# Grams in 64x64 quarters and a reordered first block in a delta-rule kernel with two MLPs

**Trace summary.** How to read it: one execution, slowest core, us unless ns; L and a number is a source line. 1 busy time by engine, 2 the same in 40 slices (tenths; PEclk the granted TensorE clock), 3 DMA queues, 4 the chain that set the end, 5 groups by cost and what they waited for, 6 DMA issues and landing times.

```text
span 1033.3 us, 21927 instructions
## 1 busy us (share of the span) xinstructions
PE 991.9 (96%) x8922; PEld 796.5 (77%) x8922; DVE 671.4 (65%) x1588; ACT 454.8 (44%) x678; POOL 68.0 (7%) x36
## 2 busy tenths in 40 slices
PE   5488999899999999999999999999999999999998
PEld 4375778687788878688878778878778888888887
DVE  7976799565588655678754669853659764444433
ACT  5144665653453543364543355353354354323422
POOL 6022000350000020000020000020000000000000
PEclk9699999999999999999999999999999999999999
DMA  9016577567565655765654856555756565476662
GB/s 292 29 28 208 205 262 258 202 234 229 172 195 152 191 157 132 235 183 169 189 155 125 255 154 195 163 164 146 192 156 196 165 177 156 134 223 193 194 191 70
DMA packets 79554, 184.06 MB, mean 178 GB/s; under 512 B 9056, under 2 KB 26464, under 8 KB 79456
## 3 DMA queue, kind: packets, MB, share of 16 engines
q1 hardware_dynamic: 79456, 182.68, 58.1%
HBM read 152.76 MB, written 29.88 MB: 177 GB/s over the span
## 4 chain that ended last, share of the span: by engine, by line
PE 83%; DVE 11%; ACT 3%; issue 2%; DMA 0%; ACTq 0%; DVEq 0%; SPq 0%
PE y_ps L1102 35%; PE h_ps L1086 34%; PE slot L937 4%; PE slot L1046 3%; DVE lanes L765 1%; PE slot L1015 1%; DVE inv_lane L771 1%; PE slot L999 1%; PE slot L1025 1%; DVE g_sb L843 1%; ACT w_hl L617 1%; PE slot L990 1%; DVE u_sb L802 1%; DVE w_hl L830 1%; DVE g_lo L857 1%
## 5 line engine op out<-in xcount | busy, mean ns | idle before, releaser
L1102 PE MATMUL y_ps<-g_hi,w_hl 128*128 128x512 f32 x1152 | 366.1, 399 | 0.5 <-DVE g_lo L857 0.5
L1086 PE MATMUL h_ps<-x_hi,w_hl 128*128 128x512 f32 x1152 | 360.0, 396 | 4.5 <-DVE g_sb L848 1.9
L1086 PEld LDWEIGHTS h_ps<-x_hi,w_hl 128*128 128x128 f32 x1152 | 211.9, 188 | 58.3 <-issue 16.5
L631 ACT CAST g_hi<-g_sb 128x512 fp32r<-128x512 f32 x192 | 119.2, 621 | 307.0 <-DVE g_sb L843 159.2
L1102 PEld LDWEIGHTS y_ps<-g_hi,w_hl 128*128 128x128 f32 x1152 | 210.4, 188 | 50.9 <-issue 6.0
L1102 PE MATMUL y_ps<-g_lo,w_hl 128*128 128x512 f32 x576 | 225.4, 391 | 0.0
L1086 PE MATMUL h_ps<-x_lo,w_hl 128*128 128x512 f32 x576 | 222.0, 392 | 0.0
L857 DVE TENSOR_TENSOR g_lo<-g_sb,g_hi 128x512 fp32r<-128x512 f32 x192 | 133.3, 694 | 84.8 <-ACT g_hi L631 84.0
L848 DVE TENSOR_TENSOR g_sb<-h_ps,e_sb 128x512 f32<-128x512 f32 x96 | 66.0, 688 | 98.6 <-ACT e_sb L626 97.6
L1102 PEld LDWEIGHTS y_ps<-g_lo,w_hl 128*128 128x128 f32 x576 | 108.2, 188 | 23.9
L1086 PEld LDWEIGHTS h_ps<-x_lo,w_hl 128*128 128x128 f32 x576 | 108.2, 188 | 23.0
(11 more groups left out here) (109 smaller groups left out, 755.8 us busy)
## 6 DMA issues: line engine op xcount, KB each, us to landing
w_hl<-w_parts SPq DMA_DIRECT2D x320, 384.0 KB, 3.2
w_parts<-w_hl SPq DMA_DIRECT2D x32, 768.0 KB, 4.9
w_raw<-w_in SPq DMA_DIRECT2D x32, 192.0 KB, 2.4
w_raw<-w_out SPq DMA_DIRECT2D x32, 192.0 KB, 2.8
k_sb<-k_tok SPq DMA_DIRECT2D x6, 768.0 KB, 6.7
kq_t<-q_t SPq DMA_DIRECT2D x12, 384.0 KB, 6.6
v_sb<-v_tok SPq DMA_DIRECT2D x6, 768.0 KB, 7.8
y_out<-out_sb SPq DMA_DIRECT2D x18, 256.0 KB, 3.9
```

The lines of the kernel that those rows point to most:

```text
L631: nc.scalar.copy(g_hi[:, g_buffer(s), :], g_sb[:]).then_inc(g_hi_ready, 1)
L1086: last = nc.tensor.matmul(h_ps[s % 2][:], w_hl[:, 0, ring, w, c * P:(c + 1) * P], x[:, m, c, :], start=(c, n) == order[0], stop=(c, n) == ...
L1102: last = nc.tensor.matmul(y_ps[c][:], w_hl[:, 1, ring, w, cols], g[:, g_buffer(s), :], start=f == 0 and n == 0, stop=f == FC - 1 and n == 2)
```

**Old kernel.**

| what | value |
|---|---|
| time, median of 3 runs | 1036.84 us (1036.8 to 1036.84) |
| profiled execution: its own time | 1035.33 us |
| its span in the trace | 1033.3 us |
| PE (TensorE matmul) busy | 991.9 us, 96% |
| PEld (weight load, overlaps PE) busy | 796.5 us, 77% |
| DVE (VectorE) busy | 671.4 us, 65% |
| ACT (ScalarE) busy | 454.8 us, 44% |
| POOL (GpSimd) busy | 68.0 us, 7% |
| chain that ended last | PE 83%, DVE 11%, ACT 3%, issue 2% |

**Task.**

```python
for t in range(S):
    kt, vt, bt = k_n[:, :, t], v[:, :, t], beta[:, :, t, None]
    y[:, :, t] = np.einsum('bhd,bhde->bhe', q[:, :, t], state)
    v_old = np.einsum('bhde,bhd->bhe', state, kt)
    state = state + bt[:, :, :, None] * np.einsum('bhd,bhe->bhde', kt, vt - v_old)
...
x = _moe_ref(x=x, **moe_kwargs)       # h = x @ w_in; ELU; @ w_out
return _moe2_ref(x=x, **moe2_kwargs)  # h = x @ w_in; h * sigmoid(1.702 h); @ w_out
```

**Patch.**

- The block of the own-keys grams that lies in the upper left (keys 0 to 63 by keys 0 to 63) is written to partitions 64 to 127, columns 0 to 63. Each gram of a head is issued as three products of 64x64 weights: `first` (64 weights by 192 columns), `second` (64 by 2x64) and `own` (64 by 64); in the first block 128, 64 and 64 columns for keys by keys, and queries as before. The mask, the sources of the inverse and the clearing (three copies in place of four) follow that layout.
- `state` is computed for two batches in a bank, two stages in place of four.
- In the first block the sum of squares for the next keys (`sums`) moves from before `gramQ` 0 to behind the first sweep, `reciprocals` to behind the last one, and other `gramQ` evictions are spread anew. The state updates are taken by VectorE after the first `g_lo`, and the next keys (`keys`, 1) after the first `g_sb`; TensorE waits for those updates before its first second product.
- One filler product (`keep_busy(1)`) follows each second half of a solve or sweep of the first block, but for the last solve.
- The first stages of a block wait for the last user of their own bank, not for all reads of the block before.

```diff
-    groups += [[("yT", 0), ("yT", 1)], [("yT", 2), ("yT", 3), ("state", 0)], [("state", 1), ("state", 2), ("state", 3)]]
+    groups += [[("yT", 0), ("yT", 1)], [("yT", 2), ("yT", 3), ("state", 0)], [("state", 1)]]
...
-    read += [("solve", (0, first)), ("solve", (0, second)), ("sums", 1), ("gramQ", 0)]
-    for r, now in (1, (1, 2)), (2, (3,)), (3, (4, 5, 6, 7)):
+    read += [("solve", (0, first)), ("solve", (0, second)), ("gramQ", 0)]
+    for r, now in (1, (1,)), (2, (2, 3)), (3, (4, 5, 6, 7)):
         read += [("sweep", (r, first)), ("sweep", (r, second)), ("solve", (r, first)), ("solve", (r, second))]
-        read += [("gramQ", j) for j in now]
-        if r == 2:
-            read += [("reciprocals", 1)]
-    read += ends
+        read += [("sums", 1)] * (r == 1) + [("reciprocals", 1)] * (r == 3) + [("gramQ", j) for j in now]
+    read += outputs
...
+def own_block(n):
+
+    rows, cols = SUB * n + HALF * (n < SUBS // 2), SUB * n
+    return slice(rows, rows + SUB), slice(cols, cols + SUB)
...
-            before = slots.before[n]
-            uses = [slots.read(x) for x in [*sources, *([] if before is None else [slots.slots[before]])]]
+            before, uses = slots.before[n], []
+            if before is not None:
+                uses = [(slots.slots[before], it)]
+            elif it:
+                last = [x for x, b in zip(table(it - 1).slots, table(it - 1).banks) if b == slots.banks[n]][-1]
+                uses = [(last, it - 1)]
...
-                    nc.scalar.copy(gq[rows, :, 0, rows],
-                                   zero[rows, :].unsqueeze(2).to_broadcast([SUB, HEADS, SUB])).then_inc(diag_cleared, 1)
+                    if i == 0:
+                        nc.scalar.copy(gq[first, :, 0, second], gq[third, :, 0, second]).then_inc(diag_cleared, 1)
+                    else:
+                        act.wait_ge(diag_cleared, it * CLEARS + 1)
+                        nc.scalar.copy(gq[third, :, 0, second if i == 1 else third],
+                                       zero[third, :].unsqueeze(2).to_broadcast([SUB, HEADS, SUB])).then_inc(diag_cleared, 1)
...
-                    pv = filled(dve, "state", i, it)[:, 0:PAIRS_B * D].rearrange("p (a e) -> p a e", e=D)
+                    pv = filled(dve, "state", i, it)[:, 0:2 * PAIRS_B * D].rearrange("p (a e) -> p a e", e=D)
...
+                    if (s, it) == (0, 0):
+                        norms("keys", 1)
...
                                             ALU.subtract).then_inc(g_lo_ready, 1)
...
+                    if (s, it) == (0, 0):
+                        for stage, i in FIRST_STATES:
+                            attention(stage, i, 0)
...
-            norms("keys", 1)
             layers(0, 2)
...
-                    for half in range(2):
-                        rows = slice(HALF * half, HALF * half + HALF)
-                        last = nc.tensor.matmul(banks[half][:, a * 2 * P:(a + 1) * 2 * P], kq_t[rows, p, 0, :],
-                                                kq_t[rows, p, :, :].rearrange("p a t -> p (a t)"), start=True, stop=True)
-                        if a == 1:
-                            last.then_inc(slot_filled, 1)
+                    for part in ("first", "second", "own"):
+                        for half in range(2):
+                            rows, ps = slice(HALF * half, HALF * half + HALF), banks[half][:, a * 2 * P:(a + 1) * 2 * P]
+                            flat = kq_t[rows, p, :, :].rearrange("p a t -> p (a t)")
+                            if part == "first":
+                                nc.tensor.matmul(ps[0:HALF, HALF:2 * P], kq_t[rows, p, 0, 0:HALF], flat[:, HALF:2 * P],
+                                                 start=True, stop=True)
+                            if part == "second":
+                                nc.tensor.matmul(ps[HALF:P, :].rearrange("p (a t) -> p a t", a=2)[:, :, HALF:P],
+                                                 kq_t[rows, p, 0, HALF:P], kq_t[rows, p, :, HALF:P], start=True, stop=True)
+                            if part == "own":
+                                last = nc.tensor.matmul(ps[HALF:P, 0:HALF], kq_t[rows, p, 0, 0:HALF], flat[:, 0:HALF],
+                                                        start=True, stop=True)
+                                if a == 1:
+                                    last.then_inc(slot_filled, 1)
...
+                if (s, it) == (0, 0):
+                    for stage, i in FIRST_STATES:
+                        emptied(pe, stage, i, 0)
...
+                if stage in ("solve", "sweep") and i[1] == HALVES[1] and (stage, i[0]) != ("solve", SUBS - 1):
+                    keep_busy(1)
```

More of the change, by code:

```diff
@@ L35 @@
 CREDIT = 1
-CONSTS_POOL, CONSTS_DVE = 11, 3
+CONSTS_POOL, CONSTS_DVE = 13, 3
 BANKS = 3
+CLEARS = 3
 FRONT = (FC, STEPS - 2)
@@ L88, in make_schedule @@
     at[FC] = [("resid", b) for b in range(RESID_BEFORE + 1, B)]
-    for n in range(SUBS):
+    for n in range(CLEARS):
         at[8 + n].append(("clear", n))
@@ L122, in make_first_block @@
     first, second = HALVES
-    ends = [("yT", b) for b in ALL] + [("state", b) for b in ALL]
+    outputs, states = [("yT", b) for b in ALL], [("state", n) for n in range(len(HALVES))]
     read = keys + [("source", (n, part)) for part in range(2) for n in range(SUBS)]
-    read += [("lanes", n) for n in range(3)] + [("clear", n) for n in range(SUBS)]
+    read += [("lanes", n) for n in range(3)] + [("clear", n) for n in range(CLEARS)]
     read += [("columns", r) for r in column_groups(23)] + [("inverse", n) for n in range(2)] + [("place", n) for n in range(SUBS)]
-    read += [("solve", (0, first)), ("solve", (0, second)), ("sums", 1), ("gramQ", 0)]
-    for r, now in (1, (1, 2)), (2, (3,)), (3, (4, 5, 6, 7)):
+    read += [("solve", (0, first)), ("solve", (0, second)), ("gramQ", 0)]
+    for r, now in (1, (1,)), (2, (2, 3)), (3, (4, 5, 6, 7)):
         read += [("sweep", (r, first)), ("sweep", (r, second)), ("solve", (r, first)), ("solve", (r, second))]
-        read += [("gramQ", j) for j in now]
-        if r == 2:
-            read += [("reciprocals", 1)]
-    read += ends
+        read += [("sums", 1)] * (r == 1) + [("reciprocals", 1)] * (r == 3) + [("gramQ", j) for j in now]
+    read += outputs
     filled = keys + [("gramQ", j) for j in range(4)] + [("solve", (0, first)), ("solve", (0, second))]
@@ L140, in make_first_block @@
             filled += [("gramQ", 2 * r), ("gramQ", 2 * r + 1)]
-    return read, filled + ends
-FIRST_STAGES, FIRST_FILLS = make_first_block()
+    return read, states, filled + outputs + states
+FIRST_STAGES, FIRST_STATES, FIRST_FILLS = make_first_block()
 FIRST_EMPTIED_BY = {**EMPTIED_BY, "gramK": "dve", "gramQ": "dve"}
@@ L180, in first_banks @@
         else:
-            banks.append((4, 0, 1, 2, 3, 4, 0, 1)[late])
+            banks.append((4, 0, 1, 2, 3, 4)[late])
             late += 1
@@ L187 @@
 TABLE = SlotTable(EMPTIED_BY, SLOTS, [n % BANKS for n in range(len(SLOTS))], STAGES)
-FIRST_TABLE = SlotTable(FIRST_EMPTIED_BY, FIRST_FILLS, first_banks(FIRST_FILLS), FIRST_STAGES)
+FIRST_TABLE = SlotTable(FIRST_EMPTIED_BY, FIRST_FILLS, first_banks(FIRST_FILLS), FIRST_STAGES + FIRST_STATES)
 def table(it):
@@ L389, in take @@
             n = slots.of[stage, i]
-            before = slots.before[n]
-            uses = [slots.read(x) for x in [*sources, *([] if before is None else [slots.slots[before]])]]
+            before, uses = slots.before[n], []
[4 more added lines that the diff above has]
+                uses = [(last, it - 1)]
+            counts = [(*table(n).read(x), n) for x, n in [*uses, *((x, it) for x in sources)]]
             for who in ("act", "dve"):
-                own = [count for reader, count in uses if reader == who]
+                own = [read_before(who, n) + count for reader, count, n in counts if reader == who]
                 if own:
-                    pe.wait_ge(slot_read[who], read_before(who, it) + max(own))
-                elif before is None:
-                    since(pe, slot_read[who], read_before(who, it))
+                    pe.wait_ge(slot_read[who], max(own))
             return bank[slots.banks[n]]
@@ L513, in _ @@
                                     pattern=[[1, P]], channel_multiplier=-1).then_inc(consts_pool, 1)
-            nc.gpsimd.affine_select(out=mask[:, 0, :], in_=mask[:, 0, :], compare_op=ALU.is_gt, fill=0.0, base=0,
-                                    pattern=[[-1, P]], channel_multiplier=1).then_inc(consts_pool, 1)
             nc.gpsimd.affine_select(out=mask[:, 1, :], in_=mask[:, 1, :], compare_op=ALU.is_gt, fill=0.0, base=0,
                                     pattern=[[1, P]], channel_multiplier=-1).then_inc(consts_pool, 1)
-            by_block = mask[:, 0, :].rearrange("p (i j) -> p i j", j=SUB)
+            by_block = mask[:, 0, :].rearrange("p (a i j) -> p a i j", a=2, j=SUB)
```

(51 more changed lines are left out.)

**Outcome.** Run time went down by 0.75%.

The changed kernel takes 1029.04 us (median, 1028.07 to 1029.59) where the kernel before took 1036.82 in runs beside it: a ratio of 0.9925, 95% interval 0.9911 to 0.994, so 6 to 9 us less. The profiled execution took 1029.59 us, with a span of 1027.9 us.

What follows compares the result with a forecast made beforehand. TensorE was taken to bound the kernel from the second block on. 1036.8 less 5 (grams) less 3.5 (first g) plus 0.5 (first key grams, fillers) gave about 1029 us, range 1022 to 1039.

Steps and rivals of the forecast that it cites:

- TensorE as the bound: From the second block on TensorE sets the pace, busy 199.72 us of every 200; what leaves its queue leaves the time.
- Corners overlap, and columns set the price: Grams: four corners work at once, a quarter fewer columns; rival: row-sharing corners do not overlap, 1050 us; slower 0.17.
- gram term: Grams on TensorE: a pair falls from 1.06 to near 0.9 us, taken as 0.13 us, about 5 us over 40.
- First key grams: First block: their instructions triple and six added filler products can be in the way, together about 0.5 us back.
- The first g: First block: keys and states move behind it, so it can start near 76 us, not 80.33; counted as 3.5 us.
- Sums and fillers: First block: the sum only changes place, perhaps nothing; six fillers can be in the way, within the 0.5 us back.
- states and clears: Merged states and the three clears act on engines with slack: nothing.

Runs made afterwards that it cites:

- the quarters alone: The kernel before with only the grams as three products, and the mask, sources and clears that follow; first block's order as before: 1030.21 us against 1036.19.
- the new order of the first block alone: The changed kernel with grams, mask, sources and clears as before; merged states, keys behind the first g and six fillers stay: 1033.90 us against 1036.19.
- 128 instructions: The changed kernel with the first block's key grams as two products (128 weights by 128 columns, then 64 by 64) in place of three: 1040.94 us.

**Why the prediction was right, with two terms off.**

**Main cause.** TensorE is busy nearly all the time from the second block on, and a pair of grams (one issue for two pairs of heads) takes less of its queue: 1.06 us before and 0.83 us after, 40 times. With the quarters alone the kernel took 1030.21 us against 1036.19, a ratio of 0.9937, so they are some 6 of the 8 us; the new order of the first block alone gave 1033.90 us, some 2.3 us less. That the sum of 1029 us met the median of 1029.04 us to a tenth is luck: the gain of the pairs was put 4.4 us too low, and 1.3 us of TensorE's waits for VectorE, 1.6 us in the first key grams and 1.6 us of a long VectorE instruction behind the first g took it back.

**TensorE as the bound: right.** It was busy 199.72 of every 200 us before and 199.47 after, at a granted clock of 1.00 (2.4 GHz).

**Corners overlap, and columns set the price: right.** The prediction feared that corners that share rows would wait for each other: 320 columns for 256, and 0.4 us more a pair. (The three products stream 384 columns through one half of the rows; the 320 left out `own`.) They do not wait. With all four corners in use and 256 columns in each, 512 to a half of the rows, a pair took 1.02 us, where 256 to a half had taken 1.06; with 192 in each corner, 0.83 us. The Trainium skill, "TensorEngine Tiling (Array Packing)", section Key Properties, says that different tiles can execute in parallel, and these three times agree.

**Size of the gram term: mis-sized, and given back in part.** The prediction priced the 24 short products of a pair at 28 ns each plus 0.2 us, and so took 0.13 us a pair, 5 us in all. The pair gained 0.24 us, some 9.4 us over 40. It goes with the columns: of an overhead on top of the stream at most some 0.06 us shows (an estimate, 0.83 less three quarters of 1.02). But with quarters alone TensorE waited 1.3 us longer for VectorE to empty a bank (2.7 against 1.4 us of idle time): when pairs come faster, an eviction further down ends last. And the first key grams, which run ahead of everything, took 7.36 us from the first eviction to the end of the eighth where 5.77 stood. So 9.4 - 1.3 - 1.6 is 6.5 us, against 6.0 measured between medians.

**First key grams: under-priced.** The prediction put these grams, issued in three products as well, and the six filler products at 0.5 us back. The grams alone cost 1.6 us, because TensorE stopped once for 1.7 us with no engine to wait for, near the end of 192 instructions where 64 stood. In other traces with three products it lasts 1.4 to 1.7 us; in those with the products as before that stretch has no such wait. With 128 instructions it left these grams, and new stops of 0.7 to 1.5 us came up once a block in code that was not edited. Each of the nine stops in all these traces ends 2.3 to 2.6 us after a transfer on a DMA queue that carries instructions (21.33 after 18.75 us in the changed kernel). That points to a wait for program code, and so does the move with the number of instructions; but no run varied the transfers by themselves, so it stays inferred.

**The first g: right on its place, incomplete on what follows.** The prediction let the first activation (`g`) start near 76 us, since the next keys and the states move behind it, and counted 3.5 us for that, 3 with the 0.5 given back. With the new order alone the first g started at 76.11 us (80.33 before), but the second at 83.37 (84.63 before): the keys, a long `g_lo` and the states now lie between them, and 1.3 of the 4.2 us were left in that trace. Between medians the new order gave 1.6 to 3.5 us. In the changed kernel the first g started at 79.21 only, since the first MLP product came 3.4 us later than in the trace of before (75.76 for 72.37): 0.9 us ahead of the first eviction, 1.6 in the key grams, 0.3 up to the first solve and 0.7 among the solves and sweeps, where the fillers are. Some of the 0.9 us is spread between executions: in another trace with the old order of the first block (the grams as 256 columns a corner) `norm_eps` took 2.00 us where 0.69 stood, and the first eviction came at 15.29 us where 14.77 stood. The two spans differ by 5.4 us and the medians by 7.8; the profiled execution of before, 1035.33 us, was 1.5 us faster than its median.

**What the prediction did not see: VectorE behind GpSimd.** The moved keys bring the first `g_lo` to where GpSimd splits weights, and it took 2.3 us where 0.69 stood. With two moves of GpSimd's work, its clearing of `state` and that split, the `g_lo` took 0.69 us again and the kernel 1025.79 us, 3.2 us less than the changed kernel. In the two traces the second g comes 4.1 us earlier: 1.6 with the `g_lo`, 1.3 with the clearing, and 1.1 with filler products of TensorE that ran at full clock there and at half of it in the changed kernel, which no run ties to GpSimd. The Trainium skill, "SBUF — State Buffer", section Who interferes with whom, says that a VectorE instruction with two SBUF inputs contends with a GpSimd instruction that reads SBUF, and that the one that comes second waits for the whole of the other. The trace agrees: the split began at 81.37 us and the `g_lo` at 81.48, and the `g_lo` ended at 83.80 us, 0.55 us after the split.

**Sums and fillers as forecast; states and clears not separated.** The sum of squares only changed place; it was on the chain before (52.20 us) and after (58.87 us). The merged states and the three clears were forecast at nothing, and no run has them alone. The fillers were expected to be in the way: without them the stretch from the first solve to the first MLP product was 0.7 us shorter in the trace, but the time, 1028.13 us, can't be told from that of the changed kernel.

**What to carry to other kernels.**

When products have 64 rows of contraction and at most 64 outputs in a useful block, count the columns that each corner of the array streams: leaving out a useless 64x64 block was worth a quarter of the columns and 0.24 of 1.06 us, at three times the instructions. Keep products of one tile shape together: two shapes in turns cost 0.68 us a turn here, where the narrow shape alone took 0.94 us for four turns. Look at the second use of what was moved earlier, not only the first: here 1.3 of 4.2 us were left one step on. When an instruction is moved to another place, look at what GpSimd does there: an unchanged `g_lo` took 1.6 us more.

**What the runs showed of the hardware that was not expected.**

- Alternating 64x128 and 64x64 products hardly overlapped: 2.7 us for 32 instructions, where 48 of 64x64 alone took 0.94 us. The Trainium skill, "TensorEngine Tiling (Array Packing)", section Key Properties, says that a change of tiling mode drains TensorE; this agrees, though here the 64x64 product also overwrote a part of the other's output, and no run told the two apart.
- A VectorE `tensor_scalar` on 32 columns, whose input was ready, lasted 0.69, 0.98 or 1.84 to 2.3 us: until the end of one GpSimd memset or of the next.
- TensorE stopped for 0.7 to 1.7 us with no engine to wait for, at places that moved when the number of instructions ahead of them changed: an edit that acts in the first 30 us of the span brought 5.9 us of such stops into the blocks behind it. All nine stops end 2.3 to 2.6 us after a transfer on a DMA queue that carries instructions; that it waits for its code is inferred from this, not shown.
